# Two-layer network with routed experts: the 128-row turns of the expert tiles move from TensorE to VectorE

## The chip, the cores and the metric
One core of one Trainium2 chip. The metric is device time in microseconds (us), the median of several executions; lower is better.

## The reference
Three stages follow each other, all in f32. Block-sparse attention gives x (1536 tokens x 512). A router picks two of eight experts per token; an expert is `relu(x @ w1[e]) @ w2[e]` (512 to 1024 to 512), and a token's two results are added with softmax weights. A last layer computes `max(0.01 h, h) @ w_out` with `h = x @ w_in` (512 to 2048 to 512).

```python
top2 = np.argpartition(-noisy_logits, 2, axis=1)[:, :2]
for e in range(E):
    for k in range(2):
        mask = top2[:, k] == e
        h = np.maximum(x[mask] @ w1[e], 0.0)
        out[mask] += top2_w[mask, k, None] * (h @ w2[e])
```

## The kernel before, in words
The program is written by hand, one instruction stream per engine, ordered by semaphores. Attention and routing come first (to about 118 us), then the expert stage (to 503 us), then the last layer.

**Expert stage.** The copies of tokens are sorted by expert into 31 tiles of 128 rows (`TILES`). For the inputs of the profile, experts 0 to 7 own 3, 3, 4, 4, 4, 4, 3, 3 tiles: tiles 0 to 27 are in use, and 28 to 30 are spare, run with the last expert's weights. F(t) is tile t's first product (x by w1, 24 matmuls of 512 columns), S(t) its second (relu(F) by w2, 24 more). Every f32 operand is held as a high and a low part, and a product is hi·hi, lo·hi and hi·lo.

**TensorE** (`tile`, L1481) per tile t: turn x of tile t (`turn_x`, L1414, 4 transposes), S(t-2), turn h of tile t-1 (`turn_h`, L1425, 8 transposes), F(t). At the end `turn_last` stands inside S(29), and S(30) has operands and a bank of its own (L1514 to 1518).

**ScalarE** (`tile`, L793) per tile: `store_row` sends y out, relu copies h out of PSUM (L796), then the high parts of turned x (L798) and turned h (L801). **VectorE** (`xT_out`, `y_out`, `hT_out`): low parts by subtraction (L1076), y out of PSUM (L1082).

**SyncE** (`load_row`, `store_tile`, L404 to 425): tiles 3 to 30 are gathered by GpSimd (L608) into a ring, stored to DRAM in tile order and loaded again as rows of x. SP's order: stores of tiles 3 to 9, row loads 3 and 4, stores 10 to 23, and from then on the row load of tile t when tile t-2 has been turned.

**GpSimd** (`load_weights`, L544): two sets of weight buffers; expert e takes the set of e-2. Per expert it fetches eight pieces of 512 KB (three ahead) and splits each in a high and a low part (L563, L565). It starts when the last F of expert e-2 is done, and goes on to w2 (piece 4) when that expert's last S is done. After the last of them (the last layer's first half) it waits until y of tile 27 lies in DRAM, gathers the two results of each token (L654) and combines the first four token tiles (L640 to 645), for which TensorE's `turn_tokens` (L1521) waits.

Of the kernel before, what the change touches and what calls it, by code (L numbers as in the profile page):

```python
# [25 lines left out]
P = 128  # L26
# [14 lines left out]
BANK = 512  # L41
# [14 lines left out]
W2 = KD * F  # L56
# [4 lines left out]
ROWS = 2  # L61
GM = TPB * 2 * E
# [12 lines left out]
def build(nc, q, k, v, w_gate, w_noise, noise, w1, w2, w_in, w_out, out):  # L75
    ctx = ExitStack()
    with ctx:
# [9 lines left out]
        ys_dram = nc.dram_tensor("y_by_tile", (TILES * P, DM), F32).ap()  # L87

# [82 lines left out]
        with ExitStack() as room:  # L171
# [10 lines left out]
            sb("under_f_hT", [P, KF * P], where=room)  # L182
# [18 lines left out]
        pool_step = sem("pool_step"); pool_waited = sem("pool_waited"); pe_waited = sem("pe_waited")  # L201
# [13 lines left out]
        neg_abs_done = sem("neg_abs_done"); exp_done = sem("exp_done"); exp1_done = sem("exp1_done"); ln_done = sem("ln_done")  # L215
# [10 lines left out]
        h_done = sem("h_done"); h_ready = sem("h_ready"); h_turned = sem("h_turned")  # L226
        hT_hi_ready = sem("hT_hi_ready"); hT_lo_ready = sem("hT_lo_ready")
# [32 lines left out]
        h_bank, hT_bank, xT_bank, y_bank = p01, p23, p45[:, 0:DM], p67[:, 0:DM]  # L260
        last_y_bank = p67[:, DM:2 * DM]
# [16 lines left out]
        def weight_piece(e, c):  # L278

            if c < KD:  # L280
                return w1[e, c * P:(c + 1) * P, :] if isinstance(e, int) else \
                    w1[bass.ds(e, 1), c * P:(c + 1) * P, :].rearrange("a p f -> p (a f)")
            r = (c - KD) * 2 * P
            if isinstance(e, int):
                return w2[e, r:r + 2 * P, :].rearrange("(a p) n -> p a n", p=P)
            return w2[bass.ds(e, 1), r:r + 2 * P, :].rearrange("o (a p) n -> p (o a) n", p=P)
# [45 lines left out]
        def _(sp):  # L332
# [327 lines left out]
        def _(act):  # L660
# [112 lines left out]
            nc.scalar.activation(r_sc[:, 2, :], r_sc[:, 1, :], ACT.Exp).then_inc(exp_done, 1)  # L773
            act.wait_ge(exp1_done, 1)
            nc.scalar.activation(r_sc[:, 4, :], r_sc[:, 3, :], ACT.Ln).then_inc(ln_done, 1)
# [17 lines left out]
            def tile(t, first=False):  # L793
                if not first:
                    act.wait_ge(h_done, t + 1)
                    nc.scalar.activation(h_row[:], h_bank[:], ACT.Relu).then_inc(h_ready, 1)  # L796
                act.wait_ge(x_turned, t + 1)
                nc.scalar.copy(xT_hi[:].rearrange("p c m -> p (c m)"), xT_bank).then_inc(xT_hi_ready, 1)  # L798
                if not first:
                    act.wait_ge(h_turned, t)  # L800
                    nc.scalar.copy(hT_hi[:].rearrange("p c m -> p (c m)"), hT_bank[:]).then_inc(hT_hi_ready, 1)  # L801
# [6 lines left out]
            tile(0, True)  # L808
            for t in range(1, FIRST):
                tile(t)  # L810
            act.wait_ge(spare_filled, 16)
            with act.Fori(FIRST, TILES) as t:
                store_row(t - FIRST)
                tile(t)
            store_row(TILES - 3)
            act.wait_ge(h_done, TILES + 1)
            nc.scalar.activation(h_row[:], h_bank[:], ACT.Relu).then_inc(h_ready, 1)
            act.wait_ge(h_turned, TILES)
            nc.scalar.copy(last_hT_hi[:].rearrange("p c m -> p (c m)"), hT_bank[:]).then_inc(hT_hi_ready, 1)
# [46 lines left out]
        def _(dve):  # L866
# [121 lines left out]
            dve.wait_ge(exp_done, 1)  # L988
# [5 lines left out]
            dve.wait_ge(ln_done, 1)  # L994
# [80 lines left out]
            def lo_part(dst, src, hi):  # L1075
                return nc.vector.tensor_tensor(dst[:].rearrange("p c m -> p (c m)"), src, hi[:].rearrange("p c m -> p (c m)").bitcast(F32), ALU.subtract)  # L1076
# [7 lines left out]
            def hT_out(t):  # L1084
                dve.wait_ge(hT_hi_ready, t + 1)
                lo_part(hT_lo, hT_bank[:], hT_hi).then_inc(hT_lo_ready, 1)

            def xT_out(t):
                dve.wait_ge(xT_hi_ready, t + 1)
                lo_part(xT_lo, xT_bank, xT_hi).then_inc(xT_lo_ready, 1)  # L1090

            xT_out(0)
            xT_out(1)
            hT_out(0)
            xT_out(2)
            y_out(0, True)
            hT_out(1)
            with dve.Fori(3, TILES) as t:
                xT_out(t)
                y_out(t - 2)  # L1100
                hT_out(t - 1)
            dve.wait_ge(hT_hi_ready, TILES)
            lo_part(last_hT_lo, hT_bank[:], last_hT_hi).then_inc(hT_lo_ready, 1)
            y_out(TILES - 2)
            y_out(TILES - 1, bank=last_y_bank)
# [76 lines left out]
        def _(pe):  # L1182
# [231 lines left out]
            def turn_x(t, half=0, uses=0):  # L1414
                if is_later(t, FIRST):
                    pe.wait_ge(x_row_loaded[half], 16 * uses)
                    rows = x_row[:, half, :]
                else:
                    pe.wait_ge(first_loaded[t], 16)
                    rows = x_first[:, t, :]  # L1420
                for c in range(KD):
                    last = nc.tensor.transpose(xT_bank[:, c * P:(c + 1) * P], rows[:, c * P:(c + 1) * P], ident[:])  # L1422
                last.then_inc(x_turned, 1)

            def turn_h():  # L1425
                for c in range(KF):
                    last = nc.tensor.transpose(hT_bank[:, c * P:(c + 1) * P], h_row[:, c * P:(c + 1) * P], ident[:])  # L1427
                return last
# [9 lines left out]
            def first_product(w):  # L1438
# [3 lines left out]
                return last  # L1442

            def first_tile_product(w):

                for half in range(2):
                    for c in range(KD):
                        hi, lo = w(c * F + 512 * half)
                        for i, part in enumerate((hi, lo)):
                            nc.tensor.matmul(h_bank[:, 512 * half:512 * half + 512], xT_hi[:, c, :], part, start=(c == 0 and i == 0), stop=False)  # L1450
                pe.wait_ge(xT_lo_ready, 1)
                for half in range(2):
                    for c in range(KD):
                        last = nc.tensor.matmul(h_bank[:, 512 * half:512 * half + 512], xT_lo[:, c, :], w(c * F + 512 * half)[0], start=False, stop=(c == KD - 1))
                return last

            def second_product(w, chunks=range(KF), bank=y_bank, hi=hT_hi, lo=hT_lo):
                return part_products(bank, chunks, hi, lo, lambda c: w(W2 + c * DM))
# [9 lines left out]
            def second_of(t, weights, first=False, between=None):  # L1468
# [5 lines left out]
                if not between:  # L1474
                    second_product(w).then_inc(tiles_done, 1)
                else:
                    second_product(w, range(KF // 2))
                    between()
                    second_product(w, range(KF // 2, KF)).then_inc(tiles_done, 1)

            def tile(t, age, half=0, uses=0):  # L1481

                older = weights_of(t - 2) if age >= 2 else None
                loads, w = weights_of(t)
                if age == 0:
                    pe.wait_ge(second_lo, len(SECOND))
                turn_x(t, half, uses)
                if age == 0:
                    keep_warm(8, p01[:, BANK:BANK + P])
                if age >= 2:  # L1490
                    second_of(t - 2, older, age == 2)
                if age >= 1:
                    pe.wait_ge(h_ready, t)
                    turn_h().then_inc(h_turned, 1)
                pe.wait_ge(w1_ready, loads)
                if age == 0:
                    pe.wait_ge(xT_hi_ready, 1)
                    first_tile_product(w).then_inc(h_done, 1)
                else:
                    pe.wait_ge(xT_lo_ready, t + 1)  # L1500
                    first_product(w).then_inc(h_done, 1)

            pe.wait_ge(table_done, 1)
            for t in range(3):
                tile(t, t)
            assert FIRST == 3 and (TILES - FIRST) % ROWS == 0
            with pe.Fori(0, (TILES - FIRST) // ROWS) as j:
                for half in range(ROWS):
                    tile(ROWS * j + FIRST + half, 3, half, j + 1)
            def turn_last():  # L1510
                pe.wait_ge(h_ready, TILES)
                turn_h().then_inc(h_turned, 1)

            older, (loads, w) = weights_of(TILES - 2), weights_of(TILES - 1)  # L1514
            second_of(TILES - 2, older, between=turn_last)
            pe.wait_ge(w2_ready, loads)
            pe.wait_ge(hT_lo_ready, TILES)
            second_product(w, range(KF), last_y_bank, last_hT_hi, last_hT_lo).then_inc(tiles_done, 1)
# [89 lines left out]
```

## Time and profile before

| | |
|---|---|
| median of 3 runs | 778.45 us (776.06 to 779.66) |
| profiled execution, first to last instruction | 774.9 us |
| TensorE busy in it | 752.8 us, 97% |
| GpSimd busy | 368.9 us, nearly all before 500 us |
| VectorE, ScalarE busy | 262.4 and 230.2 us |
| expert stage, first turn of x to first turn of the last layer | 118.0 to 502.7 us |

The trace gives the span of its execution and not a separate time; the span lies 3.5 us under the median run. A row of the trace reads: start us, duration us, engine, line, operation, what it writes <- what it reads, number of instructions merged into the row; in brackets the engine's idle time before it and what ended that.

### The profile page before, as it was taken

Reading aid. Unit: us, or ns where it says so; the run is one execution under the profiler, and the core shown is the slowest. Engines: PE = TensorE matmul, PEld = TensorE weight load, DVE = VectorE, ACT = ScalarE, POOL = GpSimd, SP = SyncE. Lnnn points to the kernel's source line nnn. Section 1 sums busy time; section 2 is a strip of 40 time slices with the busy share of each in tenths; the row PEclk is TensorE's granted clock in tenths of the full one; section 3 lists DMA queues with packets and bytes.
Section 4 is the critical chain, followed back from the end, with each engine's and each line's share of the span. In section 5 each row is a group of like instructions: output and inputs, shape, how many; then the busy total and the mean of one; then the engine's idle time right before and its main releaser. Section 6 shows DMA issues by size and latency. Waiting matters only on the chain.

```text
span 774.9 us, 13108 instructions
## 1 busy us (share of the span) xinstructions
PE 752.8 (97%) x4507; PEld 617.3 (80%) x4508; DVE 262.4 (34%) x457; ACT 230.2 (30%) x384; POOL 368.9 (48%) x313
## 2 busy tenths in 40 slices
PE   7789899999999999999999999999999999999998
PEld 6666757878888888888888888888888888888886
DVE  2878671212121222212222121255343334332223
ACT  4677762121212222121221212144222222221221
POOL 6279827469787787879388843710100000000000
PEclk9999999999999999999999999999999999999999
DMA  9899646993544526262554512271111001010001
GB/s 177 182 224 236 230 169 190 320 343 125 189 136 114 214 79 217 95 203 95 176 165 171 182 51 73 77 247 38 41 43 45 37 11 44 0 55 0 0 1 54
DMA packets 77041, 97.74 MB, mean 126 GB/s; under 512 B 45768, under 2 KB 49008, under 8 KB 76976
## 3 DMA queue, kind: packets, MB, share of 16 engines
q1 hardware_dynamic: 58832, 45.52, 21.1%
q0 software_dynamic: 12464, 43.79, 17.5%
q10 hardware_dynamic: 5712, 7.99, 2.8%
q8 instruction: 21, 0.34, 0.2%
q14 instruction: 12, 0.10, 0.0%
HBM read 75.43 MB, written 23.59 MB: 128 GB/s over the span
## 4 chain that ended last, share of the span: by engine, by line
PE 90%; DVE 4%; ACT 2%; DMA 2%; issue 1%; ACTq 1%; POOL 0%; SPq 0%; DVEq 0%; POOLq 0%
PE p L1435 43%; PE p L1540 6%; PE p L1542 6%; PE p L1541 6%; PE p L1555 6%; PE p L1557 5%; PE p L1556 5%; PE p L1427 3%; PE p L1422 2%; DMA v_win<-in_v 2%; ACT scores L668 1%; PE p L1243 1%; DVE scores L881 1%; PE p L1264 1%; PE p L1212 1%
## 5 line engine op out<-in xcount | busy, mean ns | idle before, releaser
L565 POOL TENSOR_TENSOR w_lo<-stage,w_hi 128x1024 fp32r<-128x1024 f32 x56 | 134.1, 2395 | 4.7
L1435 PE MATMUL p<-w_hi,hT_hi 128*128 x240 | 96.5, 402 | 0.0
L1435 PE MATMUL p<-w_hi,xT_hi 128*128 x240 | 96.0, 400 | 0.3 <-DVE xT_lo L1076 0.3
L654 POOL DMA_INDIRECT y_pick<-y_by_tile,slots x20 | 19.2, 959 | 157.4 <-PE p L1527 132.4
L1435 PE MATMUL p<-w_lo,hT_hi 128*128 x240 | 93.9, 391 | 0.0
L1435 PE MATMUL p<-w_lo,xT_hi 128*128 x240 | 93.6, 390 | 0.0
L1435 PE MATMUL p<-w_hi,xT_lo 128*128 x240 | 93.5, 390 | 0.0
L1435 PE MATMUL p<-w_hi,hT_lo 128*128 x240 | 93.5, 390 | 0.0
L1540 PE MATMUL p<-f_xT_hi,w_hi 128*128 (+2 forms) x200 | 77.2, 386 | 0.8 <-DVE f_xT_lo L1120 0.8
L801 ACT CAST hT_hi<-p 128x1024 fp32r<-128x1024 f32 x30 | 30.5, 1016 | 155.5 <-PE p L1427 155.5
L1541 PE MATMUL p<-f_xT_lo,w_hi 128*128 (+2 forms) x200 | 76.2, 381 | 0.0
L1542 PE MATMUL p<-f_xT_hi,w_lo 128*128 (+2 forms) x200 | 76.2, 381 | 0.0
L1555 PE MATMUL p<-w_hi,f_hT_hi 128*128 128x512 f32 x192 | 74.8, 390 | 0.1
L1556 PE MATMUL p<-w_lo,f_hT_hi 128*128 128x512 f32 x192 | 74.7, 389 | 0.0
L1557 PE MATMUL p<-w_hi,f_hT_lo 128*128 128x512 f32 x192 | 74.7, 389 | 0.0
L1128 DVE SCALAR_TENSOR_TENSOR f_h<-p,f_h 128x512 f32<-128x512 f32 x48 | 33.1, 690 | 119.9 <-ACT f_h L831 119.9
L1076 DVE TENSOR_TENSOR xT_lo<-p,xT_hi 128x512 fp32r<-128x512 f32 x31 | 21.4, 691 | 147.9 <-ACT xT_hi L798 147.9
L796 ACT ACTIVATE h_row<-p 128x1024 f32<-128x1024 f32 x30 | 30.8, 1027 | 135.5 <-PE p L1435 129.5
L831 ACT COPY f_h<-p 128x512 f32<-128x512 f32 x48 | 28.2, 588 | 143.2 <-PE p L1542 143.2
L563 POOL TENSOR_SCALAR w_hi<-stage 128x1024 fp32r<-128x1024 f32 x56 | 59.1, 1056 | 16.9 <-DMA stage<-in_moe_w 14.2
L1082 DVE COPY y_row<-p 128x512 f32<-128x512 f32 x31 | 21.5, 693 | 116.5 <-PE p L1435 116.5
L1435 PEld LDWEIGHTS p<-w_lo,hT_hi 128*128 128x128 f32 x240 | 45.0, 188 | 9.9
(231 smaller groups left out, 1281.8 us busy)
## 6 DMA issues: line engine op xcount, KB each, us to landing
stage<-in_moe_w POOLq DMA_DIRECT2D x48, 512.0 KB, 4.5
w_land<-in_moe_w SPq DMA_DIRECT2D x16, 512.0 KB, 5.2
y_by_tile<-y_row ACTq DMA_DIRECT2D x29, 256.0 KB, 2.3
x_by_tile<-x_ring SPq DMA_DIRECT2D x28, 256.0 KB, 5.5
x_row<-x_by_tile SPq DMA_DIRECT2D x28, 256.0 KB, 3.5
v_win<-in_v SPq DMA_DIRECT2D x8, 384.0 KB, 5.9
x_tokens<-x_out SPq DMA_DIRECT2D x12, 256.0 KB, 5.6
out<-f_y SPq DMA_DIRECT2D x9, 256.0 KB, 2.0
```

Of the source, the lines that this page charges most:

```text
L563: pool.tensor_scalar(w_hi[:, par, cols], stage[:, c % STAGES, :], 1.0, 1.0, ALU.mult, ALU.mult).then_inc(hi_split, 1)
L565: pool.tensor_tensor(w_lo[:, par, cols], stage[:, c % STAGES, :], w_hi[:, par, cols].bitcast(F32), ALU.subtract).then_inc(lo_split, 1)
L796: nc.scalar.activation(h_row[:], h_bank[:], ACT.Relu).then_inc(h_ready, 1)
L801: nc.scalar.copy(hT_hi[:].rearrange("p c m -> p (c m)"), hT_bank[:]).then_inc(hT_hi_ready, 1)
L1128: nc.vector.scalar_tensor_tensor(out=h, in0=f_h_bank[c % 2], scalar=0.01, in1=h, op0=ALU.mult, op1=ALU.max).then_inc(f_leaky_done, 1)
L1435: last = nc.tensor.matmul(bank, a, w, start=(c == 0 and i == 0), stop=(c == left_hi.shape[1] - 1 and i == 2))
L1540: nc.tensor.matmul(to, hi, f_xT_hi[:, cols], start=(k == 0), stop=False)
L1541: nc.tensor.matmul(to, hi, f_xT_lo[:, cols], start=False, stop=False)
L1542: last = nc.tensor.matmul(to, lo, f_xT_hi[:, cols], start=False, stop=(k == KD - 1))
L1555: nc.tensor.matmul(f_y_bank[m], f_hT_hi[:, c % 2, rows], hi, start=(c == 0), stop=False)
L1556: nc.tensor.matmul(f_y_bank[m], f_hT_hi[:, c % 2, rows], lo, start=False, stop=False)
L1557: last = nc.tensor.matmul(f_y_bank[m], f_hT_lo[:, c % 2, rows], hi, start=False, stop=(c == FC - 1))
```

## The change
- VectorE turns x of tiles 3 to 30 and h of tiles 1 to 29, in blocks of 32 x 32 (`turn_row`, `turn_parts`). A turn in blocks leaves rows in the wrong quarter, so the data is fetched with quarters exchanged: x by four DMAs of 128 runs of 512 bytes instead of one, h by way of DRAM (one store of 512 KB, four loads of 128 KB in runs of 1 KB), both issued by ScalarE. w1 and w2 are loaded with their rows in the matching order.
- S(t-3) instead of S(t-2) stands before F(t).
- F(0), F(1) and F(2) come in a row, with a second bank and buffer; x of these tiles and h of tiles 0 and 30 are still turned by TensorE.
- At the end S(28), S(29), S(30) follow each other.

```diff
 def weight_piece(e, c):
-    return w1[e, c * P:(c + 1) * P, :] ...
+    return w1[e].rearrange("(p c) f -> p c f", c=KD)[:, c, :] ...
...
 # SyncE, load_row
-    sp.dma_start(x_row[:, half, :], xs_dram[t * P:(t + 1) * P, :]).then_inc(x_row_loaded[half], 16)
+    for j in range(QUADS):
+        of = xs_dram[t * P:(t + 1) * P, j * P:(j + 1) * P].rearrange("(a r) d -> r a d", r=QUAD)
+        sp.dma_start(x_row[j * QUAD:(j + 1) * QUAD, half, :].rearrange("r (a d) -> r a d", a=QUADS), of).then_inc(x_row_loaded[half], 16)
...
 # ScalarE
+def hT_hi_out(t, to=hT_hi, used=True):
+    act.wait_ge(h_turned, t + 1)
+    if used:
+        act.wait_ge(tiles_done, t + 1)
+    nc.scalar.copy(to, hT_bank[:]).then_inc(hT_hi_ready, 1)
+def store_h(t):
+    act.wait_ge(h_ready, t + 1)
+    act.dma_start(hs_dram[t * P:(t + 1) * P, :], h_row[:]).then_inc(h_stored, 16)
+def load_h(t):
+    act.wait_ge(h_stored, 16 * t)
+    for j in range(QUADS):
+        of = rows[:, j * (F // QUADS):(j + 1) * (F // QUADS)].rearrange("(a r) f -> r a f", r=QUAD)
+        act.dma_start(h_parts[j * QUAD:(j + 1) * QUAD], of).then_inc(h_loaded, 16)
+xT_hi_out(0); xT_hi_out(1, other_xT_bank, other_xT_hi); relu_out(0); xT_hi_out(2)
+act.wait_ge(h_turned, 1)
+relu_out(1, other_h_bank); hT_hi_out(0, used=False); store_h(1)
 act.wait_ge(spare_filled, 16)
+load_h(1)
 with act.Fori(FIRST, TILES) as t:
-    store_row(t - FIRST)
-    tile(t)
+    relu_out(t - 1)
+    store_h(t - 1)
+    xT_hi_out(t)
+    hT_hi_out(t - 2)
+    store_row(t - 3)
+    load_h(t - 1)
+relu_out(TILES - 1)
+hT_hi_out(TILES - 2, last_hT_hi, used=False)
+hT_hi_out(TILES - 1)
...
 # VectorE
+def turn_row(t, half, uses):
+    dve.wait_ge(x_row_loaded[half], 16 * QUADS * uses)
+    dve.wait_ge(xT_lo_ready, t)
+    nc.vector.transpose(xT_bank.rearrange("p (c a t) -> p c a t", c=KD, a=QUADS),
+                        x_row[:, half, :].rearrange("p (a d c) -> p c a d", a=QUADS, c=KD)).then_inc(x_turned, 1)
+def turn_parts(t):
+    dve.wait_ge(h_loaded, 16 * QUADS * t)
+    dve.wait_ge(hT_lo_ready, t)
+    nc.vector.transpose(hT_bank[:].rearrange("p (c a t) -> p c a t", c=KF, a=QUADS),
+                        h_parts[:].rearrange("p a (d c) -> p c a d", c=KF)).then_inc(h_turned, 1)
+xT_out(0); xT_out(1, ...); xT_out(2); turn_row(FIRST, 0, 1); hT_out(0)
+# tile(t), for t = 3 to 30:
+    xT_out(t); turn_parts(t - 2); y_out(t - 3); hT_out(t - 2); turn_row(t + 1, ...)
...
 # TensorE
-# tile(t): turn_x(t); second_of(t - 2); turn_h(); first_product(t)
+# tile(t): second_of(t - 3); wait h_ready t; wait w1_ready, xT_lo_ready; first_product(t)
+turn_x(0); keep_warm(8); early_first_product(0, ..., between: turn_x(1))
+early_first_product(1, ..., other_h_bank, between: turn_x(2))
+pe.wait_ge(h_ready, 1); turn_h(); early_first_product(2, ...)
+pe.wait_ge(h_ready, 2); tile(FIRST, True)
+with pe.Fori(FIRST + 1, TILES) as t:
+    tile(t)
+second_of(TILES - 3, older[0])
+pe.wait_ge(h_ready, TILES); pe.wait_ge(hT_lo_ready, TILES - 1)
+turn_h()
+second_of(TILES - 2, older[1], True, last_y_bank, last_hT_hi, last_hT_lo)
+pe.wait_ge(y_ready, TILES - 2)
+second_of(TILES - 1, older[2], True)
```

## Rows read from the trace of the kernel before

**Rows 1.** The page's first part: busy time of TensorE over the span.
```profile
PE 752.8 (97%) x4507; PEld 617.3 (80%) x4508; DVE 262.4 (34%) x457; ACT 230.2 (30%) x384; POOL 368.9 (48%) x313
```

**Rows 2.** Windows: length, then PE, PEld, DVE, ACT, POOL busy; granted clock, DMA share, GB/s.
```profile
130.00:135.00 5.00, 5.00 (x26) 4.14 (x25) 0.00 (x0) 1.46 (x2) 3.78 (x5) 1.00 0.94 250
...
160.00:165.00 5.00, 5.00 (x24) 4.12 (x23) 0.69 (x1) 0.59 (x1) 0.35 (x1) 1.00 1.04 411
...
295.00:330.00 35.00, 35.00 (x172) 29.09 (x171) 7.83 (x9) 7.22 (x9) 30.16 (x21) 1.00 0.39 134
```

**Rows 3.** Timeline of one tile: turn of h, F(17), turn of x, S(16), next turn.
```profile
325.04 1.03 PE L1427 MATMUL p<-ident,h_row 128*128 128x128 f32 x8
...
325.83 0.48 PE L1435 MATMUL p<-w_hi,xT_hi 128*128 x1
...
331.37 0.60 PE L1422 MATMUL p<-ident,x_row 128*128 128x128 f32 x4
...
331.72 0.48 PE L1435 MATMUL p<-w_hi,hT_hi 128*128 x1
...
332.04 0.40 PE L1435 MATMUL p<-w_hi,hT_lo 128*128 x1
...
337.30 1.03 PE L1427 MATMUL p<-ident,h_row 128*128 128x128 f32 x8
```

**Rows 4.** Groups by line, 205 to 380 us: busy us, mean ns, idle before.
```profile
L565 POOL TENSOR_TENSOR w_lo<-stage,w_hi 128x1024 fp32r<-128x1024 f32 x32 | 76.7, 2395 | 2.7
...
L1076 DVE TENSOR_TENSOR hT_lo<-p,hT_hi 128x1024 fp32r<-128x1024 f32 x15 | 18.4, 1224 | 17.0 <-ACT hT_hi L801 17.0
...
L796 ACT ACTIVATE h_row<-p 128x1024 f32<-128x1024 f32 x14 | 14.4, 1027 | 62.2 <-PE p L1435 62.2
L801 ACT CAST hT_hi<-p 128x1024 fp32r<-128x1024 f32 x14 | 14.2, 1016 | 74.3 <-PE p L1427 74.3
...
L1076 DVE TENSOR_TENSOR xT_lo<-p,xT_hi 128x512 fp32r<-128x512 f32 x14 | 9.7, 691 | 66.1 <-ACT xT_hi L798 66.1
...
L798 ACT CAST xT_hi<-p 128x512 fp32r<-128x512 f32 x14 | 8.1, 580 | 0.0
```

**Rows 5.** The page's DMA issues: count, KB each, median us from issue to landing.
```profile
stage<-in_moe_w POOLq DMA_DIRECT2D x48, 512.0 KB, 4.5
```

**Rows 6.** SP's timeline, 125 to 175 us: loads of rows 3 and 4, and from 5.
```profile
137.86 0.94 SPq L408 DMA_DIRECT2D x_row<-x_by_tile  x2
...
163.25 9.50 SPq L408 DMA_DIRECT2D x_row<-x_by_tile  x3
```

**Rows 7.** Landing times of x_row, issued at 130 to 140 us.
```profile
DMA to landing us min/median/max: 7.4/7.4/7.5
```

**Rows 8.** The same for x_row issued at 150 to 165 us.
```profile
DMA to landing us min/median/max: 8.0/8.4/8.7
```

**Rows 9.** The same for stage (512 KB each), issued at 150 to 165 us.
```profile
DMA to landing us min/median/max: 8.0/10.1/11.0
```

**Rows 10.** TensorE's timeline: start of S(0).
```profile
133.70 0.48 PE L1435 MATMUL p<-w_hi,hT_hi 128*128 x1
```

**Rows 11.** GpSimd's timeline: last of w1 for experts 4 and 7, first result gather, last combine.
```profile
270.57 2.41 POOL L565 TENSOR_TENSOR w_lo<-stage,w_hi 128x1024 fp32r<-128x1024 f32 x1
...
381.30 0.53 POOL L518 DMA_DIRECT2D stage<-in_moe_w  x1 [11.14 <-PE p L1435]
...
398.03 2.38 POOL L565 TENSOR_TENSOR w_lo<-stage,w_hi 128x1024 fp32r<-128x1024 f32 x1
...
476.60 1.08 POOL L654 DMA_INDIRECT y_pick<-y_by_tile,slots  x1 [21.38 <-DMA y_by_tile<-y_row]
...
498.75 1.29 POOL L645 TENSOR_TENSOR stage<-stage 128x512 f32<-128x512 f32 x1
```

**Rows 12.** TensorE's timeline, 500 to 504 us: the last layer begins.
```profile
502.73 1.03 PE L1527 MATMUL p<-ident,y_pick 128*128 128x128 f32 x8
```

**Rows 13.** TensorE's waits: total us, times, longest; the longest single one.
```profile
PE p L1328 <- POOL ident L475: 1.8, 1, 1.8
```

More of the change, by code:

```diff
@@ L61 @@
 ROWS = 2
+QUAD = 32
+QUADS = P // QUAD
+assert QUADS == KD
 GM = TPB * 2 * E
@@ L1092, in _, with tile @@
+            def tile(t, half=None, uses=0, first=False):
+                xT_out(t)
+                turn_parts(t - 2)
+                y_out(t - 3, first)
+                hT_out(t - 2)
+                if half is not None:
+                    turn_row(t + 1, half, uses)
             xT_out(0)
-            xT_out(1)
+            xT_out(1, other_xT_bank, other_xT_lo, other_xT_hi)
+            xT_out(2)
+            turn_row(FIRST, 0, 1)
             hT_out(0)
-            xT_out(2)
-            y_out(0, True)
@@ L1097, in _ @@
[L1097 to L1105, printed above, removed]
+            assert ROWS == 2 and TILES % 2
+            tile(FIRST, 1, 1, True)
+            with dve.Fori(0, (TILES - FIRST - 2) // 2) as j:
+                tile(2 * j + FIRST + 1, 0, j + 2)
+                tile(2 * j + FIRST + 2, 1, j + 2)
@@ L1411, in _, with turn_x @@
             keep_warm(22, p01[:, BANK:BANK + P])
[L1414 to L1420, printed above, removed]
+            def turn_x(t, bank=xT_bank):
+                pe.wait_ge(first_loaded[t], 16)
+                if t >= 2:
+                    pe.wait_ge(xT_lo_ready, t - 1)
                 for c in range(KD):
-                    last = nc.tensor.transpose(xT_bank[:, c * P:(c + 1) * P], rows[:, c * P:(c + 1) * P], ident[:])
+                    last = nc.tensor.transpose(bank[:, c * P:(c + 1) * P], x_first[:, t, c:DM:KD], ident[:])
                 last.then_inc(x_turned, 1)
@@ L1449, in first_tile_product, with second_product @@
                         for i, part in enumerate((hi, lo)):
-                            nc.tensor.matmul(h_bank[:, 512 * half:512 * half + 512], xT_hi[:, c, :], part, start=(c == 0 and i == 0), stop=False)
-                pe.wait_ge(xT_lo_ready, 1)
+                            nc.tensor.matmul(bank[:, 512 * half:512 * half + 512], x_hi[:, c, :], part, start=(c == 0 and i == 0), stop=False)
+                if between:
+                    between()
+                pe.wait_ge(xT_lo_ready, t + 1)
                 for half in range(2):
                     for c in range(KD):
[L1454 to L1458, printed above, removed]
+                        last = nc.tensor.matmul(bank[:, 512 * half:512 * half + 512], x_lo[:, c, :], w(c * F + 512 * half)[0], start=False, stop=(c == KD - 1))
+                last.then_inc(h_done, 1)
+            def second_product(w, bank=y_bank, hi=hT_hi, lo=hT_lo):
+                part_products(bank, range(KF), hi, lo, lambda c: w(W2 + c * DM)).then_inc(tiles_done, 1)
             w_hi_flat, w_lo_flat = (a[:].rearrange("p b n -> p (b n)") for a in (w_hi, w_lo))
@@ L1503, in _ @@
-            pe.wait_ge(table_done, 1)
[L1504 to L1518, printed above, removed]
+                second_product(w, bank, hi, lo)
+            def tile(t, first=False):
+                older = weights_of(t - 3)
+                loads, w = weights_of(t)
+                second_of(t - 3, older, first)
+                pe.wait_ge(h_ready, t)
+                pe.wait_ge(w1_ready, loads)
+                pe.wait_ge(xT_lo_ready, t + 1)
+                first_product(w)
@@ new lines, in _ @@
+            pe.wait_ge(table_done, 1)
+            assert FIRST == 3
+            weights = [weights_of(t) for t in range(FIRST)]
+            pe.wait_ge(second_lo, len(SECOND))
+            turn_x(0)
+            keep_warm(8, p01[:, BANK:BANK + P])
+            pe.wait_ge(w1_ready, weights[0][0])
+            early_first_product(0, weights[0][1], h_bank, xT_hi, xT_lo, lambda: turn_x(1, other_xT_bank))
+            pe.wait_ge(w1_ready, weights[1][0])
+            early_first_product(1, weights[1][1], other_h_bank, other_xT_hi, other_xT_lo, lambda: turn_x(2))
@@ new lines, in _ @@
+            pe.wait_ge(h_ready, 1)
+            turn_h()
+            pe.wait_ge(w1_ready, weights[2][0])
+            early_first_product(2, weights[2][1], h_bank, xT_hi, xT_lo)
+            pe.wait_ge(h_ready, 2)
+            tile(FIRST, True)
+            with pe.Fori(FIRST + 1, TILES) as t:
+                tile(t)
+            older = [weights_of(TILES - 3 + i) for i in range(3)]
+            second_of(TILES - 3, older[0])
+            pe.wait_ge(h_ready, TILES)
+            pe.wait_ge(hT_lo_ready, TILES - 1)
```

112 lines of the change are left out of this document (51 added, 61 removed).

## The prediction
> **What bounds the kernel now.** I read the page first, then the windows, then the timeline of one tile. TensorE is busy for 752.8 us of a span of 774.9 [rows 1], and in the expert stage's middle it is busy for all 35 of 35 us at granted clock 1.00 [rows 2]: whatever leaves TensorE there shortens the stage, until something else comes last. The period of a tile is 337.30 - 325.04 = 12.26 us [rows 3]. In it the turn of h stands for 325.83 - 325.04 = 0.79 us and the turn of x for 331.72 - 331.37 = 0.35; the rest is two runs of 24 matmuls, 5.54 and 5.58 us. GpSimd is the other engine to watch: 30.2 of 35 us busy in the same stretch [rows 2], and between its loads it waits long for TensorE once only, 11.14 us at expert 7 [rows 11]. VectorE and ScalarE have 7.8 and 7.2 us of work in those 35 [rows 2]. The DMA engines are loaded to 0.39 there, but to 0.94 and 1.04 at the start of the stage, where the gathers run [rows 2].
>
> **The loop.** Per tile 0.79 + 0.35 = 1.14 us of turns leave TensorE for certain. The first product behind a turn also takes 332.04 - 331.72 = 0.32 us to the next [rows 3], where a run's mean is 5.54/24 = 0.23; that restart should go too, 0.09 twice. So the new period is 12.26 - 1.14 - 0.18 = 10.94 us; bounds 10.87 (48 products at the mean of a run, without any restart) and 11.12 (only the turns go). Over the 24 tiles from F(6) to F(30) it gives back 24 x 1.32 = 31.7 us.
>
> What covers the work moved? VectorE gains two operations a tile. No row shows a turn on it; the nearest are 128x512 and 128x1024 out of PSUM, 0.69 and 1.22 us [rows 4], so its work would be 0.69 + 1.22 + 0.69 for low parts and y, and 1.9 for turns: 4.5 us of 10.94. I take these as low ends and twice them as high ones, from GpSimd's 128x1024 operation on two SBUF operands (2.40 us [rows 4]); even then VectorE has 6.4 of 10.94. I take the low ends, the same engine and shapes. The Trainium skill (SBUF — State Buffer, Door 1: The DMA port swizzle) says that SBUF is read in lines of 16 bytes and that accesses which each go to a new line pay for it; a turn here steps by 16 bytes (x) and 32 (h). By that the high ends hold, and the sum below would be some 2 us longer; no run here shows it yet.
>
> The chain of h: relu 1.03 us, store, load, turn 1.22, ScalarE's 1.02, VectorE's 1.22 [rows 4]. S(t-1) starts three runs (16.4 us) after S(t-3) ends. ScalarE issues the loads some 3 us after that end (y's copy and the high part of h(t-2) come first), and the last 4 us are the turn and the two copies: 9 us are left for the loads' landing, where 512 KB take 4.5 in the median [rows 5]. The store has as long: relu(t) is queued behind load_h(t-1), which waits for the store. Store and loads move 1 MB more per tile, at 134 GB/s and 0.39 share now [rows 2] about 96 GB/s more: a share near 0.75, no saturation. S(t-3) for S(t-2) also lets GpSimd go on to w2 one tile later; for expert 4 that wait is over near 257 us (S(9) stands before F(12)), long before GpSimd gets there. The weights' changed row order moves the same bytes, behind the split of earlier pieces; without that cover it would be a landing of 4.5 us per expert. These cost nothing while the covers hold.
>
> **The start.** Here the change pays. F(0) to F(2) run from 119.5 to about 138 us and leave S(0) for later; it needs low h(0), which on VectorE is queued behind turn_row(3), which waits for row 3 of x. SP issues that load at 137.86 us, behind seven stores [rows 6]. Now it comes 0.45 later (four transposes more inside F(0), which releases the gathers), as four issues of 0.45 (the row's 0.94 is two), the last at 139.7. It lands after 7.4 us [rows 7], and behind h(1)'s store of 512 KB, 2.1 us at that stretch's 250 GB/s [rows 2]: 149.2. Turn 0.69, low h(0) 1.22, hops 0.3: S(0) starts at 151.4, where it started at 133.70 [rows 10]; TensorE stands still for about 13 us. Then S(0), F(3), S(1), F(4), S(2), five runs of 5.47: 178.8. h(2) comes in time (relu after the loads of h(1) are issued, 148; store landed, by 10.1 [rows 9], at 158.3; loads landed by 8.4 [rows 8] at 168.5; three operations later 172.4, needed at 173.3). F(5) needs row 5, which SP issues only behind the store of tile 23, at 163.25 [rows 6]. About 1.5 MB of h traffic now shares the DMA engines: 5 us at 250 to 411 GB/s [rows 2]. So 168.2, issues 1.3, landing 8.4 [rows 8], turn 0.69, high 0.58, low 0.69, hops 0.4: F(5) starts at 180.1, 1.3 us late. Two runs on, F(6) starts at 191.0. Before it started at 325.83 - 11 x 12.26 = 191.0 [rows 3]: the three tiles put in a row and the turns saved so far are all lost again. Bounds for F(6): 185 (row 3 lands in the 4.5 us of a quiet stretch, no extra traffic felt) and 199.
>
> What an idle of 13 us does to TensorE's clock no row shows: its longest wait is 1.8 us [rows 13], and every window shown has 1.00 [rows 2]. I take nothing, with S(0) at half speed, 5.5 us more, as the high end. The Trainium skill (TensorE: Matmul & The Clock Gate, What's actually happening) has the clock fall to 1.2 GHz after idling and return with activity; by it the sum would be a few us longer, within that end.
>
> **GpSimd's weights.** w1 of expert 4 is complete at 273.0 us, and of expert 7 at 400.4, or 389.3 without its wait [rows 11]. The gathers' 5 us shift both; each load's first landing beside h traffic may take about 1 us more (landings of 4.5 us in the median against 10.1 under load [rows 5, 9]), 3 by expert 4 and 6 by expert 7: 281 and 400.3. TensorE wants them for F(14) at 191.0 + 8 x 10.94 = 278.5 and F(25) at 398.8: 2.5 us of waiting at the first, none left at the second. Bounds 0 and 15.
>
> **The end.** Before, from F(30), 325.83 + 13 x 12.26 = 485.2, to the last layer's first turn it took 17.5 us [rows 3, 12]. Now F(30), S(28), S(29), S(30) are four runs, 21.9 us, with the turn of h(30), 0.79, and a new wait: the high part of h(30) is asked to wait for S(29), then ScalarE's 1.02, VectorE's 1.22 and hops, 2.7 us with TensorE idle: 25.4, or 7.9 more. GpSimd's first gather came 476.60 us, 4.4 after S(27); the last combine ends 23.4 later [rows 11]. S(27) now ends where F(30) starts, so token tile 3 is ready 27.8 us after that, and TensorE would want it at 25.4 + 1.1: some 0.8 us of waiting, if the pipeline takes up the rest.
>
> **The sum.** 31.7 (loop) + 0 (start) - 2.5 (weights) - 7.9 - 0.8 (end) = 20.5 us off. The trace gives the span alone (774.9, 3.5 under the median run); taking the difference off the median, 778.45 - 20.5 = 758.
>
> **The rivals.** *The start costs little*: row 3 and the h traffic land as in the quiet stretch, F(6) starts at 185 and GpSimd is not late: 6 + 2.5 more, 749.5. For it: much of the landing time was queueing behind other gathers; against: these stay. *GpSimd becomes the bound*: first landings grow by 3 us each instead of 1; w1 of expert 4 comes at 273.0 + 5 + 9 = 287, 8.5 us late, and of expert 7 at 389.3 + 5 + 18 = 412.3, 13.5 late in all: 11 us over the forecast, 769. For it: 30.2 of 35 us busy [rows 2]; against: only the first landing of each load is exposed, the next pieces are fetched three ahead. *Slower: the DRAM trip of h paces the loop.* ScalarE's queue makes relu(t) wait for load_h(t-1), so a tile lasts at least relu 1.03 + issue 0.4 + the store's landing + 1.8 for four issues. At 4.5 us [rows 5] that is 7.7, hidden; from a landing of 7.7 on it sets the period, and from 8.6 the gain is gone. At the 10.1 of the loaded stretch [rows 9] the period is 13.3, 24 x 2.4 = 57 us over the forecast: 815. For it: one MB more per tile; against: the middle's share of 0.39.
>
> **How the numbers follow.** Forecast 758 with 0.50 (its own range 750 to 765), the cheap start 0.17, GpSimd 0.20, the DRAM trip 0.08, and 0.05 for mixtures that cancel to within 0.5% (3.9 us, about what a measurement of this kernel can tell from no change). The range 746 to 773 takes in the first three with their unknown turns and clock and leaves out the last two cases. Faster 0.87, same 0.05, slower 0.08.
>
> **What would show it.** Right: periods near 10.9 with no turns between; S(0) some 15 us later than before and F(6) near 191; short waits of TensorE for GpSimd near F(14); 2 to 3 us idle before S(30). Wrong: ScalarE's relu waiting for the store of h in every tile (the DRAM trip), turns on VectorE of over 5 us, GpSimd's splits above 2.40 us beside VectorE's turns, or a granted clock under 1.00 after the start.

## Result and the profile after

The changed kernel takes 775.0 us in the median of 12 executions (766.5 to 782.5), the kernel before 778.8 (776.1 to 780.2): ratio 0.990 [0.988, 0.993]. By the ratio that is 7.7 us off. The forecast was 758 (20.5 off), range 746 to 773: the sign is right, the size is a little over a third, and the median lies 2 us above the range. The executions of the changed kernel now differ among themselves by 16 us, so the ratio compares those near the fastest; over all of them the medians differ by 3.8 us. The profiled execution is one of the shorter ones, 768.45 us with a span of 766.9, against the span of 774.9 before. Its decomposition (span against span) is what follows.

The page of the changed kernel answers to [rows 1] and [rows 5]: busy time, the granted clock in 40 slices, and the DMA issues (KB each, median us to landing).

```profile
PE 720.6 (94%) x4163; PEld 583.5 (76%) x4164; DVE 350.4 (46%) x514; ACT 233.3 (30%) x384; POOL 364.9 (48%) x313
...
PEclk9999999889999999999999999999999999999999
...
stage<-in_moe_w POOLq DMA_DIRECT2D x48, 512.0 KB, 6.5
h_by_tile<-h_row ACTq DMA_DIRECT2D x29, 512.0 KB, 6.3
h_parts<-h_by_tile ACTq DMA_DIRECT2D x116, 128.0 KB, 3.5
```

TensorE has lost 32.2 us of work (752.8 to 720.6), the span only 8.0: the rest came back as idle time. The trip of h costs 6.3 us for the store and 3.5 for a load in the median; a piece of weights takes 6.5 where it took 4.5. That rise comes with the trip of h: on the pages of two experiments below without it, a piece takes 4.0 (row order alone) and 4.5 (x alone).

TensorE's timeline says where the idle is. These are the starts that divide the stage, in its order: first turn of x, S(0), S(2), F(6), a later S, F(30), S(30), first turn of the last layer.

```profile
123.83 0.72 PE L1484 MATMUL p<-ident,x_first 128*128 128x128 f32 x4 [2.23 <-issue]
...
155.96 0.79 PE L1497 MATMUL p<-w_hi,hT_hi 128*128 x1 [11.95 <-DVE hT_lo L1115]
...
182.07 0.49 PE L1497 MATMUL p<-w_hi,hT_hi 128*128 x1 [0.72 <-DVE hT_lo L1115]
...
199.16 0.39 PE L1497 MATMUL p<-w_hi,xT_hi 128*128 x1
...
282.72 0.49 PE L1497 MATMUL p<-w_hi,hT_hi 128*128 x1 [1.11 <-DVE hT_lo L1115]
...
468.41 0.39 PE L1497 MATMUL p<-w_hi,xT_hi 128*128 x1
...
488.97 0.49 PE L1497 MATMUL p<-w_hi,hT_hi 128*128 x1 [2.62 <-DVE hT_lo L1115]
...
494.56 1.04 PE L1585 MATMUL p<-ident,y_pick 128*128 128x128 f32 x8
```

Stretch by stretch, in us, with the stretches of before as the prediction has them:

| stretch | before | after | change | forecast |
|---|---|---|---|---|
| to the first turn of x | 118.0 | 123.8 | +5.8 | 0 |
| first turn to F(6) | 73.0 | 75.3 | +2.3 | 0 |
| F(6) to F(30) | 294.2 | 269.3 | -25.0 | -29.2 |
| F(30) to the last layer's first turn | 17.5 | 26.2 | +8.6 | +7.9 |
| last layer | 272.2 | 272.3 | +0.1 | +0.8 |
| span | 774.9 | 766.9 | -8.0 | -20.5 |

The miss of 12.5 us is thus 5.8 ahead of the first turn, 2.3 in the start and 4.2 in the loop; behind the loop the stretches are as forecast, and the rest is rounding. The waits of TensorE and GpSimd from 115 to 510 us (us in total, times, longest) tell what the loop waits for; no row has TensorE waiting for weights:

```profile
POOL w_hi L572 <- DMA stage<-in_moe_w: 24.9, 6, 7.8
PE p L1497 <- DVE hT_lo L1115: 20.2, 8, 12.0
```

Of the 20.2 us for low h, 11.95 stand before S(0) and 2.62 before S(30). The windows around S(0) (columns as in [rows 2]) show the other half of that idle's price:

```profile
145.00:150.00 5.00, 0.00 (x0) 0.00 (x0) 0.00 (x0) 0.55 (x1) 2.13 (x3) 0.62 1.10 361
150.00:155.00 5.00, 0.00 (x0) 0.00 (x0) 1.50 (x2) 0.85 (x2) 0.94 (x1) 0.50 1.02 310
155.00:160.00 5.00, 4.04 (x10) 3.23 (x11) 3.35 (x3) 0.21 (x1) 1.97 (x3) 0.52 1.03 386
```

While TensorE stands still the granted clock falls to 0.50 of full speed, the 1.2 GHz level, and it is still 0.52 in the first 4 us of S(0): that run ends at 163.50 and takes 7.5 us, where an undisturbed one takes 5.6 to 5.8 from its first start to its last end.

The critical chain (each step followed back to what released it) shows a trip of h that comes too late, that of the S at 282.72 above: relu, store, load, turn, high part, low part; between store and load stand the four issues on ScalarE.

```profile
259.55 1.03 ACT h_row L805
...
260.76 9.59 DMA h_by_tile<-h_row
...
271.95 6.14 DMA h_parts<-h_by_tile
...
278.11 2.16 DVE p L1142
...
280.29 1.02 ACT hT_hi L817
...
281.34 1.24 DVE hT_lo L1115
```

The store took 9.59 us where the median is 6.3. GpSimd waited 7.81 us for a piece of expert 4's weights in the same stretch (up to 270.26): trip and weights arrive late together. Another late one begins differently:

```profile
344.08 0.70 DVE y_row L1121
...
346.61 0.87 ACTq L830
...
347.64 9.15 DMA h_parts<-h_by_tile
...
356.81 2.17 DVE p L1142
```

Here the chain does not come from the store of h: the loads were queued on ScalarE behind y's copy and y's store, were issued at 345.5 to 347.5, and the last took 9.15 us.

### The profile page after: what moved, and what is told of

It reads as the page before. It is cut to its first block, busy times and chain, and to the rows that moved or that the text cites. A ratio compares the mean times of both kernels' runs of the same rounds, so it can differ in the third digit from the quotient of the medians.

```text
span 766.9 us, 13159 instructions
## 1 busy us (share of the span) xinstructions
PE 720.6 (94%) x4163; PEld 583.5 (76%) x4164; DVE 350.4 (46%) x514; ACT 233.3 (30%) x384; POOL 364.9 (48%) x313
## 4 chain that ended last, share of the span: by engine, by line
PE 72%; DMA 13%; DVE 5%; ACT 3%; issue 3%; ACTq 2%; POOL 1%; SPq 0%; DVEq 0%; POOLq 0%
PE p L1497 29%; DMA h_parts<-h_by_tile 6%; PE p L1598 6%; PE p L1599 6%; PE p L1600 6%; PE p L1613 6%; PE p L1615 6%; PE p L1614 6%; DMA v_win<-in_v 3%; DMA h_by_tile<-h_row 2%; PE p L1455 2%; DVE p L1142 1%; ACTq L830 1%; ACT scores L677 1%; DVE hT_lo L1115 1%
## 5 line engine op out<-in xcount | busy, mean ns | idle before, releaser
L1497 PE MATMUL p<-w_hi,hT_hi 128*128 x240 | 95.9, 400 | 22.1 <-DVE hT_lo L1115 20.2
L1497 PE MATMUL p<-w_hi,xT_hi 128*128 x224 | 87.2, 389 | 0.2 <-issue 0.2
L1497 PE MATMUL p<-w_hi,xT_lo 128*128 x224 | 87.1, 389 | 0.0
L1497 PE MATMUL p<-w_lo,xT_hi 128*128 x224 | 87.1, 389 | 0.0
L1142 DVE STREAM_TRANSPOSE p<-h_parts 128x1024 f32<-128x1024 f32 x29 | 62.5, 2157 | 39.6 <-DMA h_parts<-h_by_tile 39.4
L1497 PEld LDWEIGHTS p<-w_hi,hT_hi 128*128 128x128 f32 x240 | 45.5, 190 | 38.1 <-issue 28.7
```

Source lines behind the costliest of these rows:

```text
L1142: nc.vector.transpose(hT_bank[:].rearrange("p (c a t) -> p c a t", c=KF, a=QUADS), h_parts[:].rearrange("p a (d c) -> p c a d", c=KF)).the ...
L1497: last = nc.tensor.matmul(bank, a, w, start=(c == 0 and i == 0), stop=(c == left_hi.shape[1] - 1 and i == 2))
```

## The experiments

**The same kernel again**, for a second profile of it.

> The changed kernel once more, beside the next three on one chip, for a second profile and more times. If the slip of the attention's end (turn of x of tile 0 at 123.8 us against 118.0) belongs to the change, it comes again within 1 us; if it is chance, the end of the attention moves by 2 us or more between the two profiles. F(5) should again start at 187 to 190 us, 63 to 65 behind the first turn of x, since row 5 of x is loaded behind the store of tile 23. Ratio 0.986 to 0.996.

Median 775.9 us, ratio 0.993 [0.990, 0.996]. This profile caught a longer execution (span 776.8). Its first turn of x stands at 122.27, 1.6 us sooner than in the first profile: between the 1 us and the 2 us that were to decide whether the slip belongs to the change, so that stays open. Its TensorE timeline has waits of other lengths:

```profile
154.19 0.79 PE L1497 MATMUL p<-w_hi,hT_hi 128*128 x1 [10.40 <-DVE hT_lo L1115]
...
189.45 0.79 PE L1497 MATMUL p<-w_hi,xT_hi 128*128 x1 [4.82 <-DVE xT_lo L1115]
...
233.56 0.79 PE L1497 MATMUL p<-w_hi,hT_hi 128*128 x1 [3.13 <-DVE hT_lo L1115]
```

F(5) waits for row 5 of x, which SP issued at 174.6, as it did in the shorter execution (174.3); the four parts now take up to 12.3 us to land instead of 8.3. The runs behind the three waits last 7.2, 8.3 and 8.4 us. F(5) starts within the 187 to 190 us that were expected, but 67.2 behind the first turn instead of 63 to 65 (63.8 in the first profile). Of the 10 us between the two profiles 5.4 arise in the start and 4.6 in the loop, in waits for landings and in the runs behind them (1.6 less ahead of the first turn and 1.6 more behind the loop cancel). That the whole spread of 16 us comes about so is not shown by two profiles; before, TensorE's longest wait is 1.8 us [rows 13] and the executions differ by 4 us.

**The row order of the weights alone**: before, with w1 and w2 in the new order and TensorE turning x and h with strided columns.

```diff
-    return w1[e, c * P:(c + 1) * P, :] ...
+    return w1[e].rearrange("(p c) f -> p c f", c=KD)[:, c, :] ...
...
-    nc.tensor.transpose(xT_bank[:, c * P:(c + 1) * P], rows[:, c * P:(c + 1) * P], ident[:])
+    nc.tensor.transpose(xT_bank[:, c * P:(c + 1) * P], rows[:, c:DM:KD], ident[:])
...
```

> The kernel before with one part of the change alone: w1 and w2 are loaded with their rows in the new order, and TensorE's turns take every fourth (x) or eighth (h) column to match. In the profile of the changed kernel the expert stage's first turn of x came at 123.8 us instead of 118.0. If the weight order does that (its loads into w_land share the DMA engines with the loads of v that the attention waits for), the first turn comes at 122 to 125 us here too and the kernel takes 5 us more than before, a ratio near 1.006. If the order is innocent (the slip came from elsewhere or from one execution to the next), the first turn stays within 1 us of 118 and the ratio within 0.998 to 1.002. In the expert stage both expect the tile's period at 12.3 us; strided columns on TensorE could add up to 0.1.

779.3 us, ratio 1.002 [1.000, 1.003]; the first turn of x stands at 118.77. The order costs nothing that the runs can tell, as the prediction had it, and most of the late first turn is not its doing.

**x alone**: before, with x of tiles 3 to 30 turned by VectorE from rows with exchanged quarters, w1 reordered, h left to TensorE and S(t-2) ahead of F(t).

```diff
 # SyncE, load_row: four DMAs; VectorE: turn_row, as in the change
-# TensorE, tile t of 3 to 30: turn_x(t); second_of(t - 2); turn_h(); first_product(t)
+# TensorE, tile t of 3 to 30: second_of(t - 2); turn_h(); first_product(t)
```

> The kernel before with x alone turned by VectorE (four row loads per tile, w1 in the new order); h stays with TensorE, S two tiles behind, the old start. My theory: the turn of x and one restart leave each period, 12.26 to 11.82 us, for 27 tiles 12 us; with no trip of h there is no wait of S for the low part of h, and TensorE's clock stays at 1.00. Less 2 to 3 us if w1's order slows the attention: ratio 0.985 to 0.988. Rival: VectorE's wait for rows of x holds up the low part of h behind it, or the turn of x was hidden in the restart anyway: ratio 0.995 to 1.00.

767.6 us (767.1 to 768.9), ratio 0.986 [0.984, 0.989]. TensorE's timeline, turns of h one tile apart:

```profile
181.17 1.03 PE L1442 MATMUL p<-ident,h_row 128*128 128x128 f32 x8
192.97 1.03 PE L1442 MATMUL p<-ident,h_row 128*128 128x128 f32 x8
```

The period is 11.8 us (12.26 before), TensorE waits for no operand from 199 to 469 us, the mean clock is 0.996 and the executions differ by 2 us. By the medians the smaller half of the change does better than the whole of it (767.6 us against 775.0 and 775.9); the shortest executions of both are alike (767.1 and 766.5), so what x alone is spared is above all the long ones.

**Low h(0) ahead of row 3**: in the changed kernel, VectorE's two operations are exchanged, so that S(0) no longer waits for a row of x.

```diff
-    turn_row(FIRST, 0, 1)
     hT_out(0)
+    turn_row(FIRST, 0, 1)
```

> The changed kernel with one pair of VectorE's steps exchanged at the start: the low part of h(0) before the turn of row 3. My theory of the start: S(0) then follows F(2) at once, at about 144 us on the scale of the changed kernel's profile instead of 156.0, TensorE's longest idle falls below 6 us, its clock stays at 1.00 or nearly, and F(6) starts 4 to 8 us earlier; the ratio to the kernel before falls from 0.990 to 0.980 to 0.986. Rival: the start is bound by row 5 and by the trip of h(1) through loaded DMA engines; then S(0) is early, the idle comes back before F(3) and S(1), F(6) gains under 2 us, and the ratio stays at 0.988 to 0.992.

778.0 us, ratio 0.999 [0.997, 1.001]: above both ranges. Of the rival the mechanism held. S(0) follows F(2) at once, the idle reappears ahead of F(3) and above all F(5), which waits for row 5, and F(6) starts 79.0 us behind the first turn (75.3 and 80.7 in the two profiles of the changed kernel). TensorE:

```profile
143.87 0.49 PE L1497 MATMUL p<-w_hi,hT_hi 128*128 x1 [0.26 <-issue]
...
152.75 0.58 PE L1497 MATMUL p<-w_hi,xT_hi 128*128 x1 [3.13 <-DVE xT_lo L1115]
...
189.27 0.79 PE L1497 MATMUL p<-w_hi,xT_hi 128*128 x1 [11.63 <-DVE xT_lo L1115]
```

SP's timeline of the same kernel shows why:

```profile
143.58 4.53 SPq L417 DMA_DIRECT2D x_row<-x_by_tile  x8
148.15 25.09 SPq L422 DMA_DIRECT2D x_by_tile<-x_ring  x14
173.37 22.82 SPq L417 DMA_DIRECT2D x_row<-x_by_tile  x16
```

Rows 3 and 4 are loaded at 143.6, then come 14 stores that wait for GpSimd's gathers, and row 5 is issued at 173.4. In this kernel the start is pinned there, not at S(0).

**Rows 5 and 6 between the stores**: the edit before, and row 5 loaded behind the store of tile 15, row 6 behind that of tile 20.

```diff
+ROW_BEHIND = {15: 5, 20: 6}
...
+    if t in ROW_BEHIND:
+        sp.wait_ge(x_turned, ROW_BEHIND[t] - ROWS + 1)
+        load_row(ROW_BEHIND[t])
```

> The changed kernel with the low part of h(0) ahead of the turn of row 3, as in the run that gained nothing, and the loads of rows 5 and 6 moved on SP from behind the store of tile 23 to behind those of tiles 15 and 20. There F(5) waited 11.6 us for its low x. Theory: row 5's place on SP pins the start; now F(5) follows S(2) with under 3 us of idle, at about 178 us instead of 189, F(6) starts about 11 us earlier, and the ratio is 0.976 to 0.984. Rival: the loaded DMA engines pin it (the gathers' own traffic): row 5 lands no earlier than 2 us before, or the stores of later tiles slip by as much, w1 of expert 2 comes late, and the ratio stays above 0.990.

766.9 us (766.0 to 768.1), ratio 0.986 [0.984, 0.988]: 11.1 us under the edit before, which differs by SP's order alone. SP now issues row 5 at 156.2 and row 6 at 168.7:

```profile
156.24 2.09 SPq L418 DMA_DIRECT2D x_row<-x_by_tile  x4
...
168.70 2.03 SPq L418 DMA_DIRECT2D x_row<-x_by_tile  x4
```

F(5) has no wait left and starts at 182.2 instead of 189.3; the longest waits in the start are 3.5 us for row 3 and 2.4 for low h(2), and the runs behind these take 8.7 and 7.4 us. That keeps the ratio above the 0.976 to 0.984 that was expected. Of the 10.9 us between the two profiles 6.2 lie in the start, where the edit is; 2.0 lie ahead of the first turn, 1.1 in the loop and 1.6 behind it. SP's order without the exchange on VectorE was not run.

**The loads of h issued by SP**: in the changed kernel, from tile 5 on SP issues the loads of h, as soon as the store has landed and the part buffer is free, and no longer behind ScalarE's high part and y store.

```diff
 # SyncE, behind the load of row t
+if t - 3 >= SP_FROM:            # SP_FROM = 6
+    load_h(t - 4)               # waits h_stored 16 * (t - 4), h_turned t - 4
...
 # ScalarE
+with act.Fori(SP_FROM, TILES) as t:
+    act.wait_ge(h_stored, 16 * t - 32)
+    step(t)                     # without load_h
```

> The changed kernel with the four loads of h of tiles 5 to 29 issued by SP as soon as the store has landed and the buffer is free, not by ScalarE behind its copy of h(t-2) and the store of y. If the order on ScalarE's queue makes the loads late, S's waits for the low part of h between F(6) and F(30), 5 us in the changed kernel's profile, nearly vanish, and its ratio falls from 0.990 to about 0.984. If the landings themselves are late (4 weight fetches of 512 KB at once on the same DMA engines), the waits stay within 2 us of 5 and the ratio within 0.987 to 0.993.

767.2 us, ratio 0.985 [0.982, 0.988]. TensorE's waits from 199 to 469 us, which were 4.6 us for low h in the changed kernel:

```profile
PE p L1516 <- DVE hT_lo L1134: 0.3, 1, 0.3
PE p L1516 <- issue: 0.2, 1, 0.2
```

F(6) to F(30) takes 200.8 to 465.6, 264.8 us instead of 269.3. The landings are no shorter; those of the loads from 199 to 469 us (3.4 in the median, 10.0 at most in the changed kernel):

```profile
DMA to landing us min/median/max: 2.4/3.6/10.1
```

So it is the place of the issue, behind ScalarE's copy and y's store, that makes the loads late, and not a longer landing. One profile does not carry the 4.5 us: with the loads on ScalarE the stretch takes 266.4 to 274.5 us in the six profiles of this document, with SP issuing them 264.8 and 267.1 (all edits). The times agree: five of these six executions are at 767.3 us or less, of the changed kernel's 24 only two.

**Two gaps**: TensorE reads the table entries of tiles 1 and 2 behind F(0), and the high part of h(30) waits for S(28) in place of S(29).

```diff
-weights = [weights_of(t) for t in range(FIRST)]
+weights = [weights_of(0)]
...
+weights += [weights_of(t) for t in range(1, FIRST)]
...
-def hT_hi_out(t, to=hT_hi, used=True):
+def hT_hi_out(t, to=hT_hi, used=True, behind=1):
...
-    act.wait_ge(tiles_done, t + 1)
+    act.wait_ge(tiles_done, t + 2 - behind)
...
-hT_hi_out(TILES - 1)
+hT_hi_out(TILES - 1, behind=2)
```

> The changed kernel with two small waits taken out: TensorE reads the table entries of tiles 1 and 2 behind F(0) instead of ahead of the first turn, and the high part of h(30) waits for S(28) instead of S(29). If the 2.2 us of idle ahead of the first turn are the reads of three tiles' entries instead of one's, that gap is gone, and with it 2 us of the gathers' start; if they are the wait for rows of x or for the code to load, it stays. The 2.6 us idle before S(30) should be gone. Together 4 to 5 us, ratio about 0.984 to 0.986; with the rival for the first gap 0.987 to 0.988.

765.2 us (760.2 to 775.5), ratio 0.984 [0.980, 0.988]. Both gaps are gone, and a new one stands where GpSimd's combine is now last:

```profile
115.81 2.56 PE L1393 MATMUL p<-ident 128*128 128x128 f32 x22
118.49 0.72 PE L1484 MATMUL p<-ident,x_first 128*128 128x128 f32 x4
...
487.11 0.66 PE L1586 MATMUL p<-ident,stage 128*128 128x128 f32 x4 [2.68 <-POOL stage L654]
```

**TensorE kept busy ahead of S(0)**, to price the clock.

```diff
     pe.wait_ge(h_ready, 2)
+    keep_warm(95, p45[:, 512:512 + P])
     tile(FIRST, True)
```

> The changed kernel with 95 transposes of a 128x128 constant on TensorE behind the third first product, about 11 us of otherwise unused work (22 of them take 2.56 us ahead of the first turn) in the 11.95 us for which TensorE stands still ahead of S(0). Theory (the price of that idle is the clock): granted clock 1.00 from 145 to 165 us in place of 0.50 to 0.62, S(0) takes 5.5 to 5.6 us in place of 7.55, F(3) starts 2 us sooner against the first turn; S(0) itself starts no sooner, since it waits for low h(0). F(6) stays where row 5 of x puts it, or moves by under 1 us, so that the whole time moves by under 2 us: ratio to the kernel before 0.987 to 0.994. Rival (S(0) is slow because its operands or the DMA traffic beside it are, and the clock column only records it): S(0) stays near 7.5 us with the clock at 1.00. Second rival (the run after an idle is all that the clock costs, and it is on the path): F(6) comes 2 us sooner too and the ratio falls by 0.003.

780.2 us, ratio 1.002 [1.000, 1.005]. The first half of the theory held: granted clock 1.00 in every window from 140 to 170 us, and S(0) takes 5.7 us (154.87 to 160.60) in place of 7.5, with the DMA engines as loaded as in the same window above (share 1.03 against 1.03). What was expected of the time did not: two later waits take the gain back and more.

```profile
155.00:160.00 5.00, 5.00 (x23) 4.12 (x24) 2.14 (x1) 0.00 (x0) 0.94 (x1) 1.00 1.03 406
...
154.87 0.49 PE L1497 MATMUL p<-w_hi,hT_hi 128*128 x1 [0.96 <-DVE hT_lo L1115]
...
180.41 0.49 PE L1497 MATMUL p<-w_hi,hT_hi 128*128 x1 [3.49 <-DVE hT_lo L1115]
...
191.55 0.79 PE L1497 MATMUL p<-w_hi,xT_hi 128*128 x1 [3.79 <-DVE xT_lo L1115]
```

S(2) starts 58.4 us after the first turn, where it started 58.2 after: low h(2) sets it, and TensorE, 2.6 us sooner there, waits 3.49 in place of 0.72, long enough for S(2) to take 7.4 us. Then row 5 took up to 11.5 us to land. Why none of ten executions was as short as the changed kernel's short ones stays open.

**All four edits together**: the diffs of low h(0) first, rows 5 and 6 between, loads of h by SP, and two gaps, in one kernel.

> All of it together: loads of h from tile 5 on issued by SP, low h(0) ahead of the turn of row 3, rows 5 and 6 loaded earlier, both small waits out. If the causes are separate, the gains add: 4 (loads) + 8 (start) + 4.5 (gaps) us beside the changed kernel, ratio 0.966 to 0.974; TensorE without idle over 3 us from F(0) to S(30), and its clock above 0.99. If GpSimd's weights then come last, TensorE waits for w1 at F(14) (a wait that no profile of the changed kernel showed), and the ratio stays at 0.976 to 0.982.

762.7 us (758.3 to 765.8), ratio 0.980 [0.977, 0.983]: better than both kernels, 12 us under the changed one by the medians, and a smaller gain than the 0.966 to 0.974 that was expected. It lies where the expectation put the case that weights come last (0.976 to 0.982), but the profile has no wait of TensorE for them: the gains did not add for another reason. TensorE's timeline (the runs F(3) and S(2), and the last layer's turns) shows what is left:

```profile
147.88 0.79 PE L1520 MATMUL p<-w_hi,xT_hi 128*128 x1 [4.25 <-DVE xT_lo L1138]
...
181.71 0.79 PE L1520 MATMUL p<-w_hi,hT_hi 128*128 x1 [4.02 <-DVE hT_lo L1138]
...
485.25 1.12 PE L1609 MATMUL p<-ident,stage 128*128 128x128 f32 x4 [2.68 <-POOL stage L670]
```

F(6) starts at 189.7 (199.2 in the changed kernel), but row 3 and the trip of h(2) still leave 8.3 us of idle in the gathers' stretch, and the runs behind take 8.1 and 8.2 us, another 5 lost to the clock. GpSimd is close behind: its last piece of w1 of expert 4 is split by 279.0 (276.60 + 2.40), and F(14), which needs it, starts at 279.62.

## Why the prediction was wrong

The turns left TensorE as forecast. What failed is the price of the covers: the landings of h, taken from the medians and the traffic of the kernel before (4.5 us in the loop, 8.4 at the start), took up to 10.0 and 10.4 us and stood on TensorE's path; the clock behind an idle was taken at nothing; and the table reads ahead of the first turn were not in the sum.

- **The loop's period: right.** Forecast 10.94 us; F stands at 300.19, 311.12 and 322.03. Both turns and both restarts went. (The lower bound of 10.87 does not follow from its words: 48 times 5.54/24 is 11.08. Nothing else hangs on it.)
- **The trip of h: the step that failed in the loop.** "9 us are left for the loads' landing, where 512 KB take 4.5 in the median." The room and the order were right: the loads follow S(t-3), y's copy and the high part. The landing was mis-sized. It was taken from the median of before; with the trip's own traffic and the weights beside it, stores take 6.3 us in the median and 9.6 at worst in the loop, and a load 9.15 in the chain above, as much as the room. The mean load was forecast well (a share near 0.75; it is 0.78 from 199 to 469 us); the longest landings were not asked for. Against 24 periods of 10.93, 262.3 us, the stretch is 6.9 longer (4.2 over the forecast, which held 2.5 for weights); 5.1 of it are TensorE's waits there, 4.6 for low h and 0.5 for issue. With the loads on SP, which have more room since they do not stand behind y's copy and the high part, 0.5 of waiting are left and the stretch is 264.8. The slower rival (the trip paces every tile, 815) did not happen: it needed a store landing of over 7.7 us in every tile.
- **The start: lost as forecast, but held by h(2) and not by row 5.** S(0) was forecast at 151.4, which is 157.2 with the first turn 5.8 later; it started at 155.96. Row 5 of x does hold F(5) in four profiles (the same kernel again, low h(0) ahead of row 3, loads of h by SP, TensorE kept busy), and loading it earlier shortens the start (79.0 to 72.8 us from the first turn to F(6)). In the profiled execution of the result F(5) has no wait: S(2) waits for low h(2), of which the prediction said "h(2) comes in time". The critical chain before it:

```profile
155.96 7.55 PE p L1497 x24
...
163.54 0.70 DVE y_row L1121
...
167.00 10.42 DMA h_parts<-h_by_tile
```

  The loads of h(2) are issued behind y of tile 0, and so behind the end of S(0), and the last lands after 10.42 us, where 8.4 were taken. S(2) starts at 182.07; the forecast's 173.3, with the first turn 5.8 later, is 179.1. On the clock after an idle of 13 us the prediction said "I take nothing": S(0) took 7.5 us, 1.8 to 1.9 more, of the 5.5 that the high end allowed. The Trainium skill (TensorE: Matmul & The Clock Gate, What's actually happening) has the clock fall to half after idling and come back with activity; the trace agrees (0.50, then 1.00 from 160 us on), and the kept-busy run shows the price, 7.5 against 5.7 us. That this price moved F(6) is not shown: with it gone S(2) started no sooner.
- **Overlooked: the table reads.** The change reads three tiles' table entries, six values, ahead of the first turn, where one tile's were read: 2.23 us of "issue" on TensorE that the sum did not have (the lines stand in the diff of the two-gaps run). The two-gaps run removes it.
- **The end of attention.** The warm-up transposes ahead of the first turn end 3.6 us later than before in this execution. In other runs they end from 0.9 us sooner (all edits) to 3.2 us later (low h(0) first); where only the weights' order differs it is 0.6, with x alone 2.5, in the second profile of the changed kernel 2.0. No run isolates a cause, so this term stays open.
- **GpSimd's 2.5 us: not seen, since TensorE was late too.** The pieces landed later (6.5 us, one wait of 7.8), and the last of w1 of expert 4 was split at 288.24, 7 us behind the forecast's 281:

```profile
285.84 2.40 POOL L574 TENSOR_TENSOR w_lo<-stage,w_hi 128x1024 fp32r<-128x1024 f32 x1
```

  F(14) started at 288.63, ten microseconds behind its own forecast of 278.5 and 0.4 behind the weights, with 0.19 us of idle before it. The distance is the same 0.4 us in the two-gaps run (281.28 and 281.67), and 0.6 with all edits (279.0 and 279.62): TensorE hardly waits for the weights, but they have nothing to spare.
- **The end: right.** The wait before S(30) is 2.62 us (forecast 2.7) and the stretch 26.15 (25.4). The combine did not make TensorE wait until the wait before S(30) was removed.
- **VectorE's turns: the high ends were nearer.** 2.16 and 1.10 us, against 1.22 and 0.69 taken and twice that as high ends. VectorE has the room for it (350.4 us busy of 766.9), but each turn of h also stands in the trip of h, 0.94 us longer than taken. The by-form groups from 205 to 380 us of the changed kernel:

```profile
L1142 DVE STREAM_TRANSPOSE p<-h_parts 128x1024 f32<-128x1024 f32 x16 | 34.5, 2158 | 16.6 <-DMA h_parts<-h_by_tile 16.5
...
L1135 DVE STREAM_TRANSPOSE p<-x_row 128x512 f32<-128x512 f32 x15 | 16.4, 1095 | 0.0
```

The Trainium skill (SBUF — State Buffer, Door 1: The DMA port swizzle) has strided reads that go to a new 16-byte line each time pay; the turns cost 1.8 and 1.6 times the low parts of their shape in [rows 4], which agrees in direction. No run turned contiguous data, so how much is the stride and how much the turn is open.

The median lies 2.0 us above the range, and the table reads alone are 2.2. The range was made of edges that add up once; in this kernel the longer waits for landings also slow the run behind them (last section), and there are such landings in several places. That this is why the median lies 6.5 us above the profiled execution fits the second profile, and is not shown further.

## What to carry to other kernels

When work leaves a saturated engine by way of a DMA trip, price the trip by the landings of the most loaded stretch and by the queue that issues it, not by a median: here moving the issue to another queue took 4.5 us out of the loop between two profiles, and 8 off the median. Look for the load that is issued last ahead of the stage (row 5 behind 14 stores) before shortening anything in front of it: S(0) 12 us sooner was worth nothing until SP's order changed. And try the parts one at a time: turning x alone was better than the whole by the medians, and steady.

## What was not expected of the hardware

The price of short waits. In all profiles of the changed kernel and its variants, behind every wait of 2.8 to 12 us for an operand of TensorE in the expert stage the next run of 24 matmuls took 7.2 to 8.7 us instead of 5.6 to 5.8; with all edits, behind waits of 4.25 and 4.02 us, the granted clock was 0.60 and 0.71 in the windows from 145 to 155 us and 0.52 from 180 to 185. Waits of 2.8 to 3.5 us so cost 4.5 to 6.6 in all. Behind the wait of 2.62 before S(30) the run took 7.2 to 7.4 us in four of the six profiles that have it, and 5.7 to 5.8 in the other two.
